# Masked softmax rows: scale and bias from two VectorE instructions with per-row scalars in place of one with a tensor as second operand

## The chip, the cores and the metric

The kernel runs on one core of one Trainium2 chip. The metric is the device time of one execution in microseconds (us), as the median of a few runs. The engines are TensorE (PE, its weight loads shown apart as PEld), VectorE (DVE), ScalarE (ACT), GpSimd (POOL) and SyncE (SP), which issues the DMAs. Each runs its own instructions in order, and they wait for one another by semaphores.

## The reference

Three layers follow one another: a hashed attention of 16 heads (2 batches of 8), a mixer with an MLP, and a routed attention with four experts. The change lies in the first. There each query sees the keys of its own bucket alone:

```python
mask = q_bucket[:, :, :, None] == k_bucket[:, :, None, :]
scores = scale * np.matmul(q, k.transpose(0, 1, 3, 2))
scores = np.where(mask, scores, -1000000000.0)
scores = scores - np.max(scores, axis=-1, keepdims=True)
attn = np.exp(scores)
attn = attn / (np.sum(attn, axis=-1, keepdims=True) + 1e-09)
return np.matmul(attn, v).astype(np.float32)
```

A row whose bucket holds no key comes out uniform: all its scores are the same large negative number.

## The kernel before, in words

Sequence length is 768 and head size 64, so the queries of a head make six row tiles of 128 rows, numbered j = 0 to 5, each with 768 scores. The mask is built into the score product: twelve rows of hash bits times a large number stand under the 64 rows of q and k, so a score of a wrong bucket comes out hugely negative. For one row tile the work goes round four engines:

- TensorE: `scores` (L330 and L331, four matmuls into one of two PSUM slots, so that the scores of tile j wait until the exponential of tile j-2 is done);
- VectorE: `row_max` (L501, the negated row maximum), then `scale_and_bias` (L509). From the maximum m of a row it makes a scale (1 if -m is under BIG/2, else 0) and a bias (-m, or 0). With scale 0 and bias 0 a wholly masked row gets exp(0) everywhere, so it is uniform. L509 does both in one instruction: a column of ones and the negated maximum stand side by side in a tile `row`, and the comparison, read twice, is multiplied by those two columns;
- ScalarE: `exp` (L425) reads the scores with that scale and bias and leaves the row sums through a second small instruction (the accumulator read) that signals that the tile is done;
- TensorE: `transposes` (L344, six of them in two halves c = 0 and c = 1), whose results ScalarE (L434, half 0) and VectorE (`turn`, L517, half 1) copy from PSUM. The next tile's transposes wait for those copies. Then the value products (L359) and the `fold` (L370).

The order on each engine is written by hand, in a function `head` for each engine. TensorE interleaves two heads: scores 0 of head h, transposes 4 of head h-1, the hash product of head h+1 (L309), scores 1, transposes 5 of h-1, scores 2, half of the value products of h-1, transposes 0, scores 3, scores 4, transposes 1, the other half, transposes 2, scores 5, fold, transposes 3. VectorE follows with the row factors (maximum, then scale and bias) in the same order, the copies between them, the normalisation of head h-2 (L543) after the first and the hash bits of head h+1 (L527) after the second copy. GpSimd meanwhile prepares the next head's operands: it scales q (L617), rounds k (L625), splits k (L632) and splits q (L640), each with operands in SBUF, each 1.5 to 1.8 us long; rounding k waits for scores 5 of the head before, splitting q for ScalarE's rounding.

Heads 0, 1, 14 and 15 are written out; heads 2 to 13 run in a hardware loop of two heads a turn, so the even heads 4 to 12 begin at the loop's branch back. GpSimd has nothing more to prepare after the operands of head 15. Behind the heads come mixer, MLP and second attention, where this change touches nothing.

Of the kernel before, what the change touches and what calls it, by code (L numbers as in the profile page):

```python
# [17 lines left out]
ALU = mybir.AluOpType  # L18
ACT = mybir.ActivationFunctionType
AXIS = mybir.AxisListType  # L20
# [5 lines left out]
P = 128  # L26
# [3 lines left out]
QT = S // P  # L30
HALF = S // 2
# [3 lines left out]
BIG = 2.0 ** 31  # L35
# [98 lines left out]
def hashed_attention(nc, mix, mlp, heads_home, early_pt, load_mixer, load_mlp_weights, mixer_in, u_s, v_rep, v_hhll, g_hlhl, part, qk_2, v_n, proj_2, con, psS, psT, psO, X):  # L134
# [13 lines left out]
    with ExitStack() as ctx:  # L148
        def sb(name, shape, dt=F32):
            return ctx.enter_context(nc.sbuf_tensor(name, shape, dt))  # L150

        def sem(name):
            return ctx.enter_context(nc.semaphore(name))
# [7 lines left out]
        mlp_home.append(sb("u_full", [P, DT, TOK]))  # L161
        sb("pt_rest", [P, QT * S - (4 + DT) * TOK])
        o_t = sb("o_t", [P, HALF])
        row = sb("one_and_negmax", [P, 2, QT, 2])
        scale_bias = sb("scale_bias", [P, 2, QT, 2])
        sums = sb("sums", [P, 2, QT])
        sums_eps = sb("sums_eps", [P, 2, QT])
# [25 lines left out]
        bias_ready = sem("bias_ready")  # L193
# [36 lines left out]
        def exists(h):  # L230

            return not isinstance(h, int) or 0 <= h < LAST
# [24 lines left out]
        with nc.Block() as block:  # L257
# [238 lines left out]
            def _(dve):  # L496
                def row_max(h, p, j):
                    if not exists(h):
                        return
                    dve.wait_ge(scores_ready, 6 * h + j + 1)  # L500
                    nc.vector.tensor_reduce(row[:, p, j, 1:2], psS[:, j % 2, :, 0:HALF], AXIS.XY,  # L501
                                            ALU.max, negate=True).then_inc(rowmax_ready, 1)

                def scale_and_bias(h, p, j):

                    if not exists(h):
                        return
                    dve.wait_ge(rowmax_ready, 6 * h + j + 1)
                    nc.vector.scalar_tensor_tensor(out=scale_bias[:, p, j, :], in0=row[:, p, j, 1:2].to_broadcast([P, 2]),  # L509
                                                   scalar=BIG / 2, in1=row[:, p, j, :], op0=ALU.is_lt,  # L510
                                                   op1=ALU.mult).then_inc(bias_ready, 1)

                def turn(h, p, j):
                    if not exists(h):
# [5 lines left out]
                def make_bits(h, p):  # L520

                    if not exists(h):
                        return
                    dve.wait_ge(hashed, h + 1)
                    if low_bound(h, 1):
                        dve.wait_ge(bits_placed, 64 * h)
                    nc.vector.tensor_scalar(bits[:], psO[:, 1, 0:HALF], least[:], factor[:],  # L527
                                            ALU.is_ge, ALU.mult).then_inc(bits_made, 1)
# [19 lines left out]
                def prologue():  # L548

                    dve.wait_ge(proj_in, 16)  # L550
                    nc.vector.tensor_scalar(pj[:, NB:2 * NB], pj[:, 0:NB], -1.0, None, ALU.mult).then_inc(negated, 1)
                    nc.vector.tensor_scalar(pj[:, R:R + NB], pj[:, R + NB:R + 2 * NB], -1.0, None, ALU.mult
                                            ).then_inc(negated, 1)
                    nc.vector.memset(row[:], 1.0)
                    nc.vector.memset(least[:], 0.0)
                    nc.vector.memset(factor[:], 0.0).then_inc(cleared, 1)
                    dve.wait_ge(cleared, 1)
                    for c in range(2):
                        nc.vector.memset(least[c * D + R:c * D + R + 2 * NB, :], TINY)
                        nc.vector.memset(factor[c * D:c * D + 2 * NB, :], -1.0)  # L560
                        nc.vector.memset(factor[c * D + R:c * D + R + 2 * NB, :], BIG).then_inc(cleared, 1)
                    dve.wait_ge(cleared, 3)
                    for c in range(2):
                        nc.vector.memset(least[c * D:c * D + NB, :], TINY)
                        nc.vector.memset(least[c * D + R:c * D + R + NB, :], 0.0)
                        nc.vector.memset(factor[c * D:c * D + NB, :], 1.0)
                        nc.vector.memset(factor[c * D + R:c * D + R + NB, :], -BIG).then_inc(cleared, 1)
                    dve.wait_ge(cleared, 5)
                    make_bits(0, 0)
                    dve.wait_ge(bits_made, 1)  # L570
                    nc.vector.tensor_copy(k_lb[0][D:KB, 0:HALF], bits[R:R + 2 * NB, :]).then_inc(bits_placed, 16)
                    dve.wait_ge(raw_in[0], 16)
                    dve.wait_ge(first_k_rounded, 1)
                    nc.vector.tensor_tensor(k_lb[0][0:D, :], raw[0][0:D, S:2 * S], k_hh[0][0:D, :].bitcast(F32),
                                            ALU.subtract).then_inc(first_k_split, 1)

                def row_factors(h, p, j):
                    row_max(h, p, j)
                    scale_and_bias(h, p, j)

                def head(h, p):
# [18 lines left out]
                    turn(h, p, 3)  # L600

                run_heads(dve, prologue, head, LAST + 2)
                dve.wait_ge(g_rounded, 1)
                split_mix(nc, 0, psS, g_hlhl).then_inc(g_split, 1)
# [1093 lines left out]
def build(nc, qk_2, v_n, proj_2, U, V, w1, w2, w_gate, wq, wk, wv, wo, out):  # L1698
    with ExitStack() as ctx:
# [72 lines left out]
        def run_mlp(ctx, home, u_split):  # L1772
            return channel_mlp(nc, ctx, home, u_split, w1_raw, w2_raw, w_in, wvg_raw, wvg_h, wvg_l, wvg_in, v_ready,
                               load_expert_weights, con, psS, psT, x_h, x_l, x_h, x_l, parts)

        hashed_attention(nc, mix, run_mlp, heads_home, early_pt, load_mixer, load_mlp_weights, mixer_in, u_s, v_rep, v_hhll, g_hlhl, part,
                         qk_2, v_n, proj_2, con, psS, psT, psO, X)
        mixer.close()
# [46 lines left out]
```

## Time and profile before

| what | value |
|---|---|
| median of 3 runs (lowest, highest) | 683.03 us (683.0, 684.14) |
| the profiled execution's own time | 684.01 us |
| its span in the profile | 681.8 us |
| PE busy | 660.0 us, 97% |
| DVE busy | 362.5 us, 53% |
| ACT busy | 383.2 us, 56% |
| POOL busy | 276.0 us, 40% |

The rows below come from the one profiled execution. Busy matmuls are pipelined and their ends are modelled, so 97% doesn't mean that TensorE is at its peak: where it stands still is read from the starts of its weight loads. An idle time in brackets names who ended it; idle time of an engine that is not the bottleneck costs nothing by itself.

### The profile page before, as it was taken

How to read it: one execution, taken by the hardware profiler on the slowest of the kernel's cores; microseconds unless marked ns; L12 is line 12 of the kernel's file. 1: busy time of each engine (PE TensorE's matmuls, PEld its weight loads, DVE VectorE, ACT ScalarE, POOL GpSimd, SP SyncE). 2: the span in 40 equal slices, each digit the busy share in tenths (PEclk: the TensorE clock that was granted, in tenths of full speed). 3: DMA queues.
4: the chain of work that ended last, by engine and by line, in shares of the span. 5: the costliest groups of instructions: out<-in, count | busy, mean ns of one | idle time of the engine just before them, and what ended most of it. 6: DMA issues, size and time to landing. Idle time of an engine off the chain costs nothing. (4 is left out here: it accounts for less than half of the span.)

```text
span 681.8 us, 11479 instructions
## 1 busy us (share of the span) xinstructions
PE 660.0 (97%) x3722; PEld 523.5 (77%) x3722; DVE 362.5 (53%) x728; ACT 383.2 (56%) x786; POOL 276.0 (40%) x225
## 2 busy tenths in 40 slices
PE   6999999999999999999999999999999989999987
PEld 4676767777676658888888888888888978788866
DVE  6788888888887754111141111411114768885582
ACT  5777777777778655333343333433335567676674
POOL 6445345354452025444564445654444013332120
PEclk9899999999999999999999999999999999999999
DMA  4223212232120893000000000000000000000102
GB/s 154 66 78 104 63 63 65 68 107 70 63 65 19 232 315 81 0 0 0 1 0 0 0 0 0 0 0 0 0 0 31 2 1 1 1 1 32 62 1 92
DMA packets 26921, 31.33 MB, mean 46 GB/s; under 512 B 9664, under 2 KB 20880, under 8 KB 26896
## 3 DMA queue, kind: packets, MB, share of 16 engines
q1 hardware_dynamic: 26896, 31.01, 14.4%
q8 instruction: 14, 0.23, 0.1%
q14 instruction: 11, 0.09, 0.0%
HBM read 26.75 MB, written 3.15 MB: 44 GB/s over the span
## 5 line engine op out<-in xcount | busy, mean ns | idle before, releaser
L889 DVE SCALAR_TENSOR_TENSOR hid_l<-psT,hid_h 128x512 fp32r<-128x512 f32 x48 | 33.2, 692 | 207.0 <-ACT hid_h L869 207.0
L425 ACT ACTIVATE probs<-psS,scale_bias 128x768 f32<-128x768 f32 x96 | 95.1, 991 | 41.2 <-DVE scale_bias L509 41.1
L920 POOL TENSOR_TENSOR w_l<-w_raw,w_h 128x512 fp32r<-128x512 f32 x48 | 61.7, 1285 | 95.6 <-ACT w_h L858 95.6
L501 DVE TENSOR_REDUCE one_and_negmax<-psS 128x1 f32<-128x768 f32 x96 | 91.5, 953 | 7.7 <-PE psS L331 6.5
L344 PE MATMUL psT<-ident,probs 128*128 128x128 f32 x576 | 83.6, 279 | 2.8 <-ACT w_raw L434 1.2
L344 PEld LDWEIGHTS psT<-ident,probs 128*128 128x128 f32 x576 | 66.5, 142 | 25.6 <-issue 11.3
L869 ACT ACTIVATE hid_h<-psT 128x512 fp32r<-128x512 f32 x48 | 28.8, 600 | 93.7 <-PE psT L819 93.7
L925 POOL TENSOR_TENSOR w_l<-w_raw,w_h 128x512 fp32r<-128x512 f32 x48 | 61.9, 1289 | 34.2 <-ACT w_h L862 34.2
L819 PE MATMUL psT<-x_h,w_h 128*128 x192 | 74.8, 390 | 0.1
L819 PE MATMUL psT<-x_h,w_l 128*128 x192 | 74.7, 389 | 0.0
L833 PE MATMUL psS<-hid_h,w_h 128*128 128x512 f32 x192 | 74.7, 389 | 0.0
L833 PE MATMUL psS<-hid_l,w_h 128*128 128x512 f32 x192 | 74.7, 389 | 0.0
L833 PE MATMUL psS<-hid_h,w_l 128*128 128x512 f32 x192 | 74.7, 389 | 0.0
L819 PE MATMUL psT<-x_l,w_h 128*128 x192 | 74.7, 389 | 0.0
L330 PE MATMUL psS<-k_hh,q_lh 128*128 128x384 f32 x192 | 72.8, 379 | 1.9 <-ACT probs L425 1.9
L862 ACT ACTIVATE w_h<-w_raw 128x512 fp32r (+1 forms) x48 | 30.3, 631 | 72.3 <-PE psS L833 72.3
L331 PE MATMUL psS<-k_lb,q_hb 76*128 76x384 f32 x192 | 65.6, 342 | 0.0
L640 POOL TENSOR_TENSOR q_lh<-q,q_hb 64x768 fp32r<-64x768 f32 x16 | 29.4, 1836 | 59.2 <-ACT q_hb L449 59.1
L330 PEld LDWEIGHTS psS<-k_hh,q_lh 128*128 128x128 f32 x192 | 36.7, 191 | 13.4 <-issue 10.0
L1664 POOL TENSOR_TENSOR ek_hh<-ek_hh,one 64x384 fp32r<-64x384 f32 x14 | 11.5, 823 | 79.7 <-DVE ek_ll L988 79.7
L819 PEld LDWEIGHTS psT<-x_h,w_h 128*128 128x128 f32 x192 | 36.1, 188 | 7.8 <-issue 0.3
L833 PEld LDWEIGHTS psS<-hid_l,w_h 128*128 128x128 f32 x192 | 36.1, 188 | 7.6
(188 smaller groups left out, 1425.0 us busy)
## 6 DMA issues: line engine op xcount, KB each, us to landing
raw<-qk SPq DMA_DIRECT2D x15, 768.0 KB, 4.5
w_raw<-w SPq DMA_DIRECT2D x16, 256.0 KB, 6.4
w_raw<-w SPq DMA_DIRECT2D x4, 1024.0 KB, 8.6
raw_v<-v_n SPq DMA_DIRECT2D x16, 192.0 KB, 2.3
out<-wqk_raw SPq DMA_DIRECT2D x11, 256.0 KB, 2.0
raw<-qk SPq DMA_DIRECT2D x2, 384.0 KB, 3.3
q_hb<-bits SPq DMA_DIRECT2D x30, 18.0 KB
k_lb<-bits SPq DMA_DIRECT2D x30, 18.0 KB
```

Source lines behind the costliest of these rows:

```text
L330: nc.tensor.matmul(psS[:, slot, c, 0:HALF], q_lh[p][:, q], k_hh[p][:, k], start=True, stop=False)
L331: last = nc.tensor.matmul(psS[:, slot, c, 0:HALF], q_hb[p][0:KB, q], k_lb[p][0:KB, k], start=False, stop=True)
L344: last = nc.tensor.transpose(psT[:, c, n * P:(n + 1) * P], probs[j % 3][:, kt * P:(kt + 1) * P], con["ident"][:])
L425: nc.scalar.activation(probs[j % 3][:].rearrange("p (c n) -> p c n", c=2), psS[:, j % 2, :, 0:HALF], ACT.Exp, bias=scale_bias[:, p, j, 1:2 ...
L501: nc.vector.tensor_reduce(row[:, p, j, 1:2], psS[:, j % 2, :, 0:HALF], AXIS.XY, ALU.max, negate=True).then_inc(rowmax_ready, 1)
L640: nc.gpsimd.tensor_tensor(q_lh[p][0:D, :], q8[:], q_hb[p][0:D, :].bitcast(F32), ALU.subtract).then_inc(q_split, 1)
L819: last = nc.tensor.matmul(psT[:, s, 0:TOK], w[s][:, dt, :], u[:, dt, tok], start=(dt == 0 and m == 0), stop=(dt == DT - 1 and m == 2))
L833: last = nc.tensor.matmul(y[dt], w[s][:, dt, :], h[s][:], start=(begins and m == 0), stop=(ends and m == 2))
L862: nc.scalar.activation(w2_h[s][:].rearrange("p a b -> p (a b)"), w2_raw[:, f, :], ACT.Copy).then_inc(w2_rounded, 1)
L889: nc.vector.scalar_tensor_tensor(out=hid_l[s][:], in0=psT[:, s, 0:TOK], scalar=0.0, in1=hid_h[s][:].bitcast(F32), op0=ALU.max, op1=ALU.sub ...
L920: nc.gpsimd.tensor_tensor(w1_l[s][:], w1_raw[:, f, :, :], w1_h[s][:].bitcast(F32), ALU.subtract).then_inc(w1_split, 1)
L925: nc.gpsimd.tensor_tensor(w2_l[s][:].rearrange("p a b -> p (a b)"), w2_raw[:, f, :], w2_h[s][:].rearrange("p a b -> p (a b)").bitcast(F32) ...
```

## The change

One instruction with two columns becomes two instructions with one column each. The first compares the negated maximum with BIG/2 and writes the scale. The second compares again, multiplies by the negated maximum as a per-row scalar operand, writes the bias, and signals ScalarE. The column of ones is no longer needed, so its memset goes too. The wait for the row maximum stays, ahead of the first.

```diff
-        row = sb("one_and_negmax", [P, 2, QT, 2])
+        negmax = sb("negmax", [P, 2, QT])
...
-                    nc.vector.tensor_reduce(row[:, p, j, 1:2], psS[:, j % 2, :, 0:HALF], AXIS.XY,
+                    nc.vector.tensor_reduce(negmax[:, p, j:j + 1], psS[:, j % 2, :, 0:HALF], AXIS.XY,
                                             ALU.max, negate=True).then_inc(rowmax_ready, 1)
...
                     dve.wait_ge(rowmax_ready, 6 * h + j + 1)
-                    nc.vector.scalar_tensor_tensor(out=scale_bias[:, p, j, :], in0=row[:, p, j, 1:2].to_broadcast([P, 2]),
-                                                   scalar=BIG / 2, in1=row[:, p, j, :], op0=ALU.is_lt,
-                                                   op1=ALU.mult).then_inc(bias_ready, 1)
+                    least_neg = negmax[:, p, j:j + 1]
+                    nc.vector.tensor_scalar(scale_bias[:, p, j, 0:1], least_neg, BIG / 2, None, ALU.is_lt)
+                    nc.vector.tensor_scalar(scale_bias[:, p, j, 1:2], least_neg, BIG / 2, least_neg, ALU.is_lt,
+                                            ALU.mult).then_inc(bias_ready, 1)
...
-                    nc.vector.memset(row[:], 1.0)
```

Only VectorE's order changes. The first place is the stretch of a head from the maximum of row tile 1 to its tile 2, with the copy of the transposes (L517, L518 in the changed kernel) and the hash bits (L527, L528) between. Before:

```order
L501 TENSOR_REDUCE one_and_negmax<-psS 128x1
L509 SCALAR_TENSOR_TENSOR scale_bias<-one_and_negmax 128x2
L517 COPY pt<-psT 128x3x128
L527 TENSOR_SCALAR bits<-psO,least,factor 128x384
L501 TENSOR_REDUCE one_and_negmax<-psS 128x1
L509 SCALAR_TENSOR_TENSOR scale_bias<-one_and_negmax 128x2
```

The same stretch of VectorE's program in the changed kernel:

```order
L501 TENSOR_REDUCE negmax<-psS 128x1
L510 TENSOR_SCALAR scale_bias<-negmax 128x1
L511 TENSOR_SCALAR scale_bias<-negmax 128x1
L518 COPY pt<-psT 128x3x128
L528 TENSOR_SCALAR bits<-psO,least,factor 128x384
L501 TENSOR_REDUCE negmax<-psS 128x1
L510 TENSOR_SCALAR scale_bias<-negmax 128x1
L511 TENSOR_SCALAR scale_bias<-negmax 128x1
```

Two instructions stand where one stood, twice in this stretch, and the copy and the bits move back by one place each.

The second place is the end of a head: row tile 5, the copy of transposes 3 (here in the tile that is called w_raw), and tile 0 of the next head. VectorE before:

```order
L501 TENSOR_REDUCE one_and_negmax<-psS 128x1
L509 SCALAR_TENSOR_TENSOR scale_bias<-one_and_negmax 128x2
L517 COPY w_raw<-psT 128x3x128
L501 TENSOR_REDUCE one_and_negmax<-psS 128x1
L509 SCALAR_TENSOR_TENSOR scale_bias<-one_and_negmax 128x2
```

And in the changed kernel:

```order
L501 TENSOR_REDUCE negmax<-psS 128x1
L510 TENSOR_SCALAR scale_bias<-negmax 128x1
L511 TENSOR_SCALAR scale_bias<-negmax 128x1
L518 COPY w_raw<-psT 128x3x128
L501 TENSOR_REDUCE negmax<-psS 128x1
L510 TENSOR_SCALAR scale_bias<-negmax 128x1
L511 TENSOR_SCALAR scale_bias<-negmax 128x1
```

The copy that TensorE's transposes 4 wait for now stands behind two small instructions instead of one.

## Rows read from the trace of the kernel before

**Rows 1.** page, the groups of instructions: ScalarE's exponential and what it waited for
```profile
L425 ACT ACTIVATE probs<-psS,scale_bias 128x768 f32<-128x768 f32 x96 | 95.1, 991 | 41.2 <-DVE scale_bias L509 41.1
```

**Rows 2.** Windows view, heads 2 to 14: busy PE, PEld, DVE, ACT, POOL, then clock
```profile
37.00:223.00 186.00, 185.53 (x1188) 130.96 (x1187) 155.25 (x289) 141.35 (x274) 83.44 (x51) 1.00 0.22 71
```

**Rows 3.** Source view, line 509: ns min/median/max of its 96 instructions
```profile
L509 DVE SCALAR_TENSOR_TENSOR scale_bias<-one_and_negmax x96: 160/162/664, 11.2 to 236.5; 128x2 f32<-128x2 f32 x96
```

**Rows 4.** Waits view, heads 2 to 14: who waited for whom, total us, times, longest
```profile
PEld psT L344 <- DVE w_raw L517: 1.8, 6, 0.3
PEld psT L344 <- DVE pt L517: 0.6, 2, 0.3
```

**Rows 5.** Timeline, head 13 into 14: start, us, engine, line, operation
```profile
207.68 1.47 POOL L625 TENSOR_TENSOR k_hh<-raw,one 128x768 fp32r<-128x768 f32 x1 [3.39 <-PE psS L331]
...
208.62 0.54 DVE L509 SCALAR_TENSOR_TENSOR scale_bias<-one_and_negmax 128x2 f32<-128x2 f32 x1
...
208.96 0.43 PEld L344 LDWEIGHTS psT<-ident,probs 128*128 128x128 f32 x3
209.08 0.55 DVE L517 COPY pt<-psT 128x384 f32<-128x384 f32 x1
...
209.68 0.31 PEld L344 LDWEIGHTS psT<-ident,probs 128*128 128x128 f32 x3 [0.29 <-DVE pt L517]
```

**Rows 6.** Timeline, head 14 into 15, where GpSimd has no work left
```profile
222.90 0.16 DVE L509 SCALAR_TENSOR_TENSOR scale_bias<-one_and_negmax 128x2 f32<-128x2 f32 x1
222.98 0.55 DVE L517 COPY w_raw<-psT 128x384 f32<-128x384 f32 x1
...
223.23 0.76 PEld L344 LDWEIGHTS psT<-ident,probs 128*128 128x128 f32 x6
...
224.23 0.19 PEld L330 LDWEIGHTS psS<-k_hh,q_lh 128*128 128x128 f32 x1 [0.24 <-ACT probs L425]
```

**Rows 7.** Timeline, TensorE's transposes at the start of head 8, a loop turn
```profile
123.53 0.81 PEld L344 LDWEIGHTS psT<-ident,probs 128*128 128x128 f32 x6
```

**Rows 8.** Timeline, head 13, from the scores of row tile 1 to those of 4
```profile
196.68 0.19 PEld L330 LDWEIGHTS psS<-k_hh,q_lh 128*128 128x128 f32 x1 [0.60 <-issue]
...
197.69 0.96 DVE L501 TENSOR_REDUCE one_and_negmax<-psS 128x1 f32<-128x768 f32 x1
...
198.69 0.16 DVE L509 SCALAR_TENSOR_TENSOR scale_bias<-one_and_negmax 128x2 f32<-128x2 f32 x1
...
200.82 0.16 DVE L509 SCALAR_TENSOR_TENSOR scale_bias<-one_and_negmax 128x2 f32<-128x2 f32 x1
...
201.91 0.19 ACT L425 ACTIVATION_READ_ACCUMULATOR probs<-psS,scale_bias 128x1 f32 x1
...
202.29 0.19 PEld L330 LDWEIGHTS psS<-k_hh,q_lh 128*128 128x128 f32 x1
```

**Rows 9.** Grouped lines by form, VectorE to 250 us: busy us and mean ns of one
```profile
L517 DVE COPY pt<-psT 128x384 f32<-128x384 f32 x48 | 26.4, 551 | 16.6 <-PE psT L344 16.6
L527 DVE TENSOR_SCALAR bits<-psO,least,factor 128x384 f32<-128x384 f32 x16 | 10.7, 669 | 1.5 <-PE psO L309 1.5
```

**Rows 10.** Timeline, VectorE: two instructions of an immediate scalar with no wait between
```profile
3.40 0.17 DVE L551 TENSOR_SCALAR pj<-pj 128x6 f32<-128x6 f32 x1 [0.54 <-PEq L96]
3.48 0.17 DVE L552 TENSOR_SCALAR pj<-pj 128x6 f32<-128x6 f32 x1
```

**Rows 11.** Timeline, head 0: per-row scalars under a GpSimd instruction
```profile
5.86 1.81 POOL L640 TENSOR_TENSOR q_lh<-q,q_hb 64x768 fp32r<-64x768 f32 x1
...
6.63 0.68 DVE L527 TENSOR_SCALAR bits<-psO,least,factor 128x384 f32<-128x384 f32 x1 [1.53 <-PE psO L309]
```

**Rows 12.** Timeline, head 0: row tile 1's factors
```profile
12.96 0.57 DVE L509 SCALAR_TENSOR_TENSOR scale_bias<-one_and_negmax 128x2 f32<-128x2 f32 x1
```

**Rows 13.** Timeline, second attention: an immediate scalar, six columns, under a GpSimd instruction
```profile
653.51 0.40 POOL L1677 TENSOR_TENSOR mixed<-esummed,ergate 128x128 f32<-128x128 f32 x1 [0.85 <-DVE esummed L1591]
...
653.61 0.32 DVE L1576 TENSOR_SCALAR esums_eps<-esums 128x6 f32<-128x6 f32 x1
```

## The prediction

> **What bounds the kernel now.** I read the page's groups first. ScalarE's exponential waited 41.1 us for line 509, the instruction that the change replaces [rows 1]. That looks like a large prize, but ScalarE is not the bottleneck: the windows show TensorE busy in 185.53 of the 186.00 us of heads 2 to 14, at full granted clock [rows 2]. So a wait counts here only where TensorE itself stands still behind it.
>
> The source view of line 509 gives the next clue: 160 ns at least, 162 in the median, 664 at most, for one unchanged shape [rows 3]. The timeline shows why. In head 13 it starts at 208.62, takes 0.54 and ends at 209.16; GpSimd's rounding of k started at 207.68, took 1.47 and ended at 209.15 [rows 5]. The instruction was held until GpSimd was done. In head 14 GpSimd has nothing left to do, and the same instruction takes 0.16 [rows 6]. From its start to that of the copy behind it are 0.46 us when held and 0.08 when not [rows 5, 6]: a hold costs 0.38.
>
> Does TensorE feel it? The waits view has TensorE waiting for that copy 8 times in heads 2 to 14, 2.4 us in all, 0.30 each [rows 4]. These are the starts of heads 2, 3, 5, 7, 9, 11, 13 and 14: transposes 4 stop half-way, from 208.96 on, until the copy ends at 209.63, and go on at 209.68 (0.05 from the end to the wake-up) [rows 5]. Without a hold all six run through [rows 6]. The even heads 4 to 12 start later anyway, at the loop's branch, and there the six take 0.81 against 0.76, so only 0.05 of the hold is left [rows 6, 7]. Of the 41.1 us, at most 2.4 and 5 x 0.05 lie on TensorE's path in these heads.
>
> A second chain has to be read with it, since VectorE is nearly full between row tiles 1 and 2. Scores 1 start at 196.68, the maximum follows at 197.69, scale and bias (not held) at 198.69, then copy, bits, the next maximum, scale and bias at 200.82, the exponential, and its accumulator read ends at 201.91 + 0.19 = 202.10. Scores 4 need that PSUM slot and start at 202.29 [rows 8]. With the wake-up of 0.05 the slack is 0.14 us. Whatever VectorE takes longer there, twice per head, eats this slack first and then stops TensorE.
>
> **What the pair costs.** The first new instruction has an immediate scalar. Such a one on 128x6 takes 0.17, and the next one starts 0.08 behind its start [rows 10]; that is also the 0.08 between an unheld line 509 and its copy [rows 6], so one column will be near 0.16. The second has a per-row scalar as well. The bits instruction has two of them and takes 669 ns, where a copy of the same 384 columns from PSUM takes 551 [rows 9]: 0.118 for two. One costs between nothing (if its read hides behind the first instruction) and 0.12 (if two are read side by side); I take half, 0.06, since reading them one after the other fits the number best. So the pair ends 0.08 + 0.16 + 0.06 = 0.30 after its start, against 0.16 now, and everything behind it on VectorE and ScalarE is late by e = 0.14 where line 509 was not held. The bounds of e are 0.08 and 0.20.
>
> Is the pair still held? In head 0 the bits instruction, with two per-row scalars in SBUF and its tensor in PSUM, ran from 6.63 to 7.31 wholly under a GpSimd instruction (5.86 to 7.67) in 0.68, its usual time [rows 9, 11]. So the reads of per-row scalars do not collide. Line 509 reads two tensors from SBUF; the pair reads one. I take it as not held. (The Trainium skill, "SBUF — State Buffer", section "Who interferes with whom", says the same of instructions with at most one SBUF input outside the modes that use both ports, and that the loser of a collision blocks for the whole instruction; rows 5 agree with the blocking. Its page "VectorE: DVE Perf Modes", section "Rules for kernel authors", speaks against the change: it wants fewer instructions in a chain, whatever the semaphores. By it the pair loses everywhere; by the rows it loses only where line 509 was free.)
>
> **The sum, with e = 0.14.**
> - Turn between heads, 8 times: the hold of 0.38 goes and 0.14 comes, a gain of 0.24, which fits into TensorE's 0.30: 1.92 us. What is late next is the same copy, by 0.06.
> - The five loop turns: 0.05 each, 0.25; the rest of the hold is hidden by the branch.
> - Scores 4 in heads 1 to 14: two pairs add 0.28, the slack takes 0.14, TensorE waits 0.14: 14 x 0.14 = 1.96 lost. This is new waiting. Behind scores 4 TensorE's queue holds transposes 1, value products, transposes 2 and scores 5, and all are late with it.
> - Row tile 3 is held too, but before the change TensorE waits for nothing from it, so I count nothing.
> - Tile 0 is held in every head; scores 2, which wait for its exponential, are not on the long chain, so nothing. If that cover went, its 0.38 less 0.14 could only be gained.
> - Head 15 has no hold now, and TensorE waits there for the last exponential of head 14 [rows 6]. Two pairs lie in that chain up to the mixer: 0.28 lost.
> - Head 0: nothing of another head covers it. Tile 1's factors are held for 0.57 against 0.16 [rows 3, 12], and the exponential, scores 3 and all that follow wait: 0.41 - 0.14 = 0.27 gained. Its tile 5 is held like the others, 0.24: together 0.5.
> - The memset: off the path, nothing. No DMA moves and no semaphore is added, so SP's queue and GpSimd's order stay as they are; GpSimd's instructions get no earlier except with the head itself.
>
> Gain 1.92 + 0.25 + 0.5 - 1.96 - 0.28 = 0.43 us. The profiled execution would go from 684.01 to 683.6; it lies 0.98 above the median of 683.03, to which I apply the same 0.43: 682.6.
>
> The sum hangs on e. Per 0.01 us of e it moves by (8 + 28 + 2 + 2) x 0.01 = 0.4 us; it changes sign at e = 0.15.
>
> **Rivals.**
> - *The pair is cheap, e = 0.08* (the per-row scalar hides behind the first instruction). For it: the two overlap by half in rows 10. Against it: the bits instruction starts just as early behind its copy and still takes 0.12 longer. Then 8 x 0.30 + 0.25 + 0.6 - 14 x 0.02 - 0.16 = 2.8 gained: 680.2.
> - *The scalar costs all of 0.12, e = 0.20.* For it: a single read would look the same in the bits instruction if two go together. Then 8 x 0.18 + 0.25 + 0.4 - 14 x 0.26 - 0.40 = -1.95: 685.0.
> - *The pair is held as well* (the slower one, and the case in which the change doesn't do what it should). In the second attention an instruction with one SBUF tensor of six columns and an immediate started at 653.61 under a GpSimd instruction that ended at 653.91, and took 0.32 where the same shape takes 0.17 when free, ending at 653.93 [rows 10, 13]. So this kind can be held too. If a single column is treated like six, every hold stays and e comes on top: 14 turns x 0.14 + 1.96 + 0.28 + head 0 with three held tiles in line, 0.42 = 4.6 lost: 687.7. If only the second of the pair is held, the turns stay as today and 1.96 + 0.28 are lost: 685.3. It decides the sign as soon as one of the two is held. Against it: one column can't be shared out between two ports as six can. [...]
>
> **How the numbers follow.** A measurement of this kernel tells about 0.2%, 1.4 us, from no change. My case, e from 0.12 to 0.16, spans 1.2 gained to 0.4 lost; with errors of the small terms I give it 0.50, of which 0.38 within 0.2%, 0.10 faster and 0.02 slower. The cheap pair gets 0.18, the dear scalar 0.13, the held pair 0.19 in its two forms. So faster 0.28, same 0.38, slower 0.34. The range goes from just above the cheap pair's 680.2 (its e may also lie between) to above 685.3 and short of 687.7: 680.5 to 686.0.
>
> **What would show it.** Right: lines 510 and 511 with one duration each, near 0.16 and 0.22, and no long tail under GpSimd's instructions; the copy behind them 0.22 after the start of the first; TensorE's waits for that copy down from 0.30 to under 0.1; and a new wait of TensorE at scores 4 for ScalarE's exponential, some 0.14 in each head. If line 511 takes 0.16 or 0.28, the first or second rival holds. A maximum of 0.5 or more on line 510 is the third. No new wait at scores 4 would make my largest loss wrong.

## The result and the profile after

The median is 679.51 us (679.42 to 681.69, 6 runs) against 685.61 us of the kernel before (683.0 to 687.98, 6 runs): a ratio of 0.9923, with a 95% interval of 0.9896 to 0.995. The forecast of 682.6 and its range from 680.5 are missed on the good side. Since a part of the executions of either kernel has a stretch in head 0 at half of TensorE's clock, I compare below only those at full clock from end to end: 682.61 to 683.45 before (33 of 71 in three later series, median 682.86), 679.42 to 680.47 after, four of five under 679.54. The change itself is worth 3.2 us from lowest to lowest, 3.4 between the medians of these. That the rest of the 6.1 is the clock's is likely but not shown, since those six runs before have no clock on record.

The page, ScalarE's exponential and what it waited for (busy us, mean ns, idle before). ScalarE still waits 32.1 us, which again says nothing of TensorE:

```profile
L425 ACT ACTIVATE probs<-psS,scale_bias 128x768 f32<-128x768 f32 x96 | 95.2, 991 | 32.2 <-DVE scale_bias L511 32.1
```

The source view of the two new instructions (ns min/median/max). Where the one instruction ran from 160 to 664 [rows 3], these have one duration each. The per-row scalar costs 0.05, the pair is never held:

```profile
L510 DVE TENSOR_SCALAR scale_bias<-negmax x96: 153/154/155, 12.3 to 234.3; 128x1 f32<-128x1 f32 x96
L511 DVE TENSOR_SCALAR scale_bias<-negmax x96: 201/204/206, 12.4 to 234.3; 128x1 f32<-128x1 f32 x96
```

The timeline of head 13 into 14, as in [rows 5] (start, us, engine, line, operation; the copy is now L518). The pair runs wholly under GpSimd's rounding of k, and TensorE's six transposes run through:

```profile
205.61 1.47 POOL L625 TENSOR_TENSOR k_hh<-raw,one 128x768 fp32r<-128x768 f32 x1 [3.30 <-PE psS L331]
...
206.56 0.15 DVE L510 TENSOR_SCALAR scale_bias<-negmax 128x1 f32<-128x1 f32 x1
206.63 0.20 DVE L511 TENSOR_SCALAR scale_bias<-negmax 128x1 f32<-128x1 f32 x1
...
206.75 0.55 DVE L518 COPY pt<-psT 128x384 f32<-128x384 f32 x1
...
206.89 0.77 PEld L344 LDWEIGHTS psT<-ident,probs 128*128 128x128 f32 x6
```

From the start of the pair to that of the copy are 0.19 (held 0.46, not held 0.08 [rows 5, 6]); the factors are ready 0.27 after the start (0.16 before where not held). So e, what the pair adds where nothing was held, is 0.11 here, not 0.14.

The waits view of TensorE's weight loads from 35 to 221 us (total, times, longest). Both rows of [rows 4] are gone, and no wait for ScalarE has come in their place:

```profile
PEld psO L359 <- issue: 24.0, 130, 0.3
PEld psT L344 <- issue: 16.1, 27, 0.6
PEld psS L330 <- issue: 7.8, 13, 0.6
PEld psO L309 <- issue: 2.2, 13, 0.2
```

The starts of the scores, head by head, close the sum of the two profiles. From scores 0 of head 2 to scores 0 of head 15 it went from 185.59 to 182.67 us:

| piece | predicted, us | measured, us |
|---|---|---|
| heads 0 and 1, from the first row maximum to scores 0 of head 2 | -0.5 | -0.50 |
| 8 turns between heads, scores 0 to scores 1 | -1.92 | -2.10 |
| 5 loop turns, scores 0 to scores 1 | -0.25 | -0.19 |
| 5 loop turns, scores 5 of the head before to scores 0 | 0 | -0.73 |
| scores 1 to scores 5 (14 heads predicted, 13 measured) | +1.96 | +0.12 |
| head 15, scores 0 to the first matmul of the MLP | +0.28 | +0.20 |

These measured pieces add up to -3.2 (the other starts of scores 0 hold -0.02 more), like the 3.2 us at full clock. The first is the least sure: both profiled executions run 3.41 us of it at half clock, and one of the 14 heads of the row on scores 1 to 5, head 1, lies in it. The two profiled executions differ by less, 684.01 to 681.69, because the first row maximum of the one after starts at 11.35 and not at 10.26. That is a race in head 0, which the experiment e6 takes out.

### The profile page after: what moved, and what is told of

The parts are those of the page before. It is cut to its first block and busy times, and to the rows that moved or that the text cites. A ratio compares the mean times of both kernels' runs of the same rounds, so it can differ in the third digit from the quotient of the medians.

```text
span 679.5 us, 11574 instructions
## 1 busy us (share of the span) xinstructions
PE 658.0 (97%) x3722; PEld 523.3 (77%) x3722; DVE 357.3 (53%) x823; ACT 383.1 (56%) x786; POOL 275.8 (41%) x225
## 5 line engine op out<-in xcount | busy, mean ns | idle before, releaser
L425 ACT ACTIVATE probs<-psS,scale_bias 128x768 f32<-128x768 f32 x96 | 95.2, 991 | 32.2 <-DVE scale_bias L511 32.1
L501 DVE TENSOR_REDUCE negmax<-psS 128x1 f32<-128x768 f32 x96 | 91.6, 954 | 10.7 <-PE psS L331 9.1
L344 PE MATMUL psT<-ident,probs 128*128 128x128 f32 x576 | 81.8, 278 | 2.1 <-ACT w_raw L434 1.2
L330 PE MATMUL psS<-k_hh,q_lh 128*128 128x384 f32 x192 | 72.8, 379 | 2.4 <-ACT probs L425 1.6
L331 PE MATMUL psS<-k_lb,q_hb 76*128 76x384 f32 x192 | 65.6, 342 | 0.0
L330 PEld LDWEIGHTS psS<-k_hh,q_lh 128*128 128x128 f32 x192 | 36.7, 191 | 13.9 <-issue 9.8
L819 PEld LDWEIGHTS psT<-x_h,w_l 128*128 128x128 f32 x192 | 36.1, 188 | 7.6
```

What stands on the lines that cost most here:

```text
L330: nc.tensor.matmul(psS[:, slot, c, 0:HALF], q_lh[p][:, q], k_hh[p][:, k], start=True, stop=False)
L331: last = nc.tensor.matmul(psS[:, slot, c, 0:HALF], q_hb[p][0:KB, q], k_lb[p][0:KB, k], start=False, stop=True)
L344: last = nc.tensor.transpose(psT[:, c, n * P:(n + 1) * P], probs[j % 3][:, kt * P:(kt + 1) * P], con["ident"][:])
L425: nc.scalar.activation(probs[j % 3][:].rearrange("p (c n) -> p c n", c=2), psS[:, j % 2, :, 0:HALF], ACT.Exp, bias=scale_bias[:, p, j, 1:2 ...
L501: nc.vector.tensor_reduce(negmax[:, p, j:j + 1], psS[:, j % 2, :, 0:HALF], AXIS.XY, ALU.max, negate=True).then_inc(rowmax_ready, 1)
L819: last = nc.tensor.matmul(psT[:, s, 0:TOK], w[s][:, dt, :], u[:, dt, tok], start=(dt == 0 and m == 0), stop=(dt == DT - 1 and m == 2))
```

## Experiments

Theory A: the change removes holds by GpSimd at row tiles 5, 3 and 0, and a pair where nothing was held costs next to nothing. Rival B is the prediction's own: pairs at tiles 1 and 2 make scores 4 late. The other rivals stand in the expectations. In the kernels that mix both forms the pair is L511 and L512, the one instruction L515.

**Pair at row tile 5 alone** (e1).

```diff
+                    if j in (5,):
+                        least_neg = row[:, p, j, 1:2]
+                        nc.vector.tensor_scalar(scale_bias[:, p, j, 0:1], least_neg, BIG / 2, None, ALU.is_lt)
+                        nc.vector.tensor_scalar(scale_bias[:, p, j, 1:2], least_neg, BIG / 2, least_neg, ALU.is_lt,
+                                                ALU.mult).then_inc(bias_ready, 1)
+                        return
                     nc.vector.scalar_tensor_tensor(out=scale_bias[:, p, j, :], in0=row[:, p, j, 1:2].to_broadcast([P, 2]),
```

> Of the change only row tile 5: its scale and bias come from the two instructions, tiles 0 to 4 keep the one. Theory A (from the trace of the change: holds matter at tile 5 through the transposes and at tile 3 through the loop's branch): TensorE's waits for the copy half-way in transposes 4 fall from 0.30 to under 0.1, the even heads' scores 0 still start 1.94 us after scores 5, as before; 2.3 to 3.0 us faster than the kernel before, that is some 0.7 us short of the change. Rival B (the sum of the prediction: tile 3 gives nothing, the pairs at tiles 1 and 2 cost 2 us): faster by 2.3, and so faster than the change, which should then keep under 1 us of it.

Measured: 681.5 us (681.36 to 683.66, 12 runs), ratio 0.9966 [0.995, 0.9981]; 681.36 to 681.75 at full clock, 1.3 less than before. The turns gain what they gain in the change (2.11), but the even heads of the loop still start scores 0 at 1.91 to 1.94 after scores 5. Both theories had expected 2.3 or more. What is missing is lost elsewhere: in heads 2, 3, 5, 7, 9, 11, 13 and 14 scores 4 now start 5.77 to 5.79 after scores 1, where it was 5.61 or 5.62. The timeline of head 13 shows why, VectorE and GpSimd, with TensorE's first weight load of scores 1:

```profile
192.77 1.81 POOL L638 TENSOR_TENSOR k_lb<-raw,k_hh 64x768 fp32r<-64x768 f32 x1
...
193.87 0.73 DVE L515 SCALAR_TENSOR_TENSOR scale_bias<-one_and_negmax 128x2 f32<-128x2 f32 x1
194.24 0.19 PEld L330 LDWEIGHTS psS<-k_hh,q_lh 128*128 128x128 f32 x1 [0.60 <-issue]
...
194.53 0.55 DVE L523 COPY w_raw<-psT 128x384 f32<-128x384 f32 x1
194.99 0.54 DVE L549 TENSOR_TENSOR X<-psO,rinv 128x384 f32 x1
195.46 0.94 DVE L501 TENSOR_REDUCE one_and_negmax<-psS 128x1 f32<-128x768 f32 x1
```

Row tile 0's factors are held until GpSimd's split of k ends (194.58). When GpSimd gets there is set by scores 5 of the head before, so a quicker tile 5 only makes the hold longer: 0.73, where the kernel before has 0.52 at the same place:

```profile
196.25 0.52 DVE L509 SCALAR_TENSOR_TENSOR scale_bias<-one_and_negmax 128x2 f32<-128x2 f32 x1
```

VectorE goes through copy and normalisation without a gap and is late for the row maximum of tile 1: 1.22 after the start of scores 1 (194.24), where it was 1.01 [rows 8].

**Pair at row tile 3 alone** (e2): as e1 with `if j in (3,)`.

> Of the change only row tile 3. Theory A: ScalarE finishes its copy of transposes 2 earlier by about 0.3, TensorE's sequencer reaches the loop's branch earlier, and the even heads 4 to 12 start their scores 0 about 1.80 us after scores 5 in place of 1.94; if the copy half-way in transposes 4 then sets the time (it is still held through tile 5) nothing of it is kept, otherwise up to 0.7 us. Rival B: nothing anywhere, the distance stays 1.94.

Measured: 683.38 us (682.46 to 687.35, 12 runs), ratio 0.9998 [0.9982, 1.0015]. Scores 0 of the even loop heads come 1.83 to 1.87 after scores 5 in place of 1.93 to 1.96 (0.51 in five heads), and the half-way stop of their transposes 4 grows by the same 0.51. Tile 3 alone gives nothing, because tile 5 takes it back.

**Pair at the held tiles 0, 3 and 5** (e3): as e1 with `if j in (0, 3, 5)`.

> The two instructions at row tiles 0, 3 and 5, which GpSimd held, and the one instruction at 1, 2 and 4, which it did not. Theory A: the pairs at 1 and 2 cost TensorE next to nothing, because what scores 4 wait is hidden by matmuls still in the array; so within 0.5 us of the change, 3 to 4 us faster than before. Rival B: the waits at scores 4 were real and cost some 1 to 2 us; then 1 to 2 us faster than the change.

Measured: 680.05 us (679.49 to 680.14, 5 runs), ratio 0.9938 [0.9916, 0.9959]. Two heads take 28.09 us, with the whole change 28.11, before 28.55. So pairs at tiles 1, 2 and 4 cost 0.02 in two heads when the others are there, and Rival B falls.

**Pair at tiles 1 and 2 alone** (e8), where nothing was held: the prediction's largest term by itself. As e1 with `if j in (1, 2)`.

> The pair at row tiles 1 and 2 alone, where the one instruction was not held; the other tiles keep it. This is the term of the prediction that went wrong, by itself. Theory A (the slack ahead of scores 4 is not 0.14 but 0.20, since their weight load is issued 0.06 before TensorE can use it, and two pairs add 2 x 0.10 = 0.20): scores 1 to scores 4 5.61 -> 5.68, scores 4 to scores 5 0.05 shorter, two heads still 28.55 us, undisturbed runs 682.6 to 682.9 as before the change. Rival B (the prediction's: what comes after the slack is kept): 0.06 to 0.14 lost in each of 14 heads, two heads 28.67 to 28.83, 683.5 to 684.6.

Measured: 682.91 us (682.69 to 685.88, 12 runs), ratio 0.999 [0.9971, 1.0009]; 682.69 to 682.94 at full clock, before 682.79 to 683.15 beside it. Scores 4 come 5.67 to 5.68 after scores 1 (5.61 before), scores 5 after another 4.26 to 4.28 (4.31 to 4.33 before). Nothing is lost, so Rival B falls here too. Where the 0.06 goes can be seen in head 13: first the kernel before, then the whole change (where tiles 1 and 2 have the pair too), TensorE's matmuls (PE) and weight loads (PEld) at the end of scores 3 (L331) and the begin of scores 4 (L330):

```profile
202.29 0.34 PE L331 MATMUL psS<-k_lb,q_hb 76*128 76x384 f32 x1
...
202.46 0.34 PE L330 MATMUL psS<-k_hh,q_lh 128*128 128x384 f32 x1
```

```profile
200.04 0.19 ACT L425 ACTIVATION_READ_ACCUMULATOR probs<-psS,scale_bias 128x1 f32 x1
...
200.21 0.34 PE L331 MATMUL psS<-k_lb,q_hb 76*128 76x384 f32 x1
200.28 0.19 PEld L330 LDWEIGHTS psS<-k_hh,q_lh 128*128 128x128 f32 x1
200.39 0.34 PE L330 MATMUL psS<-k_hh,q_lh 128*128 128x384 f32 x1
```

The weight load of scores 4 waits for the accumulator read (200.04 + 0.19 + 0.05 = 200.28) and starts 0.07 after the matmul ahead of it; before, it started together with that matmul, at 202.29 [rows 8]. But the matmul that uses the weights starts 0.18 after the one ahead, before 0.17. The weight load had 0.06 of its own to spare.

**A third instruction** (e5): is the cover used up?

```diff
                     nc.vector.tensor_scalar(scale_bias[:, p, j, 0:1], least_neg, BIG / 2, None, ALU.is_lt)
+                    nc.vector.tensor_scalar(spare[:, p, j:j + 1], least_neg, BIG / 2, None, ALU.is_lt)
```

> The change with a third one-column instruction between the two, whose output nothing reads: the factors come 0.07 us later in every row tile. Theory A (slack ahead of scores 4 just used up): two thirds in the chain cost 0.14 in each of 14 heads, 2.0; 8 turns between heads 0.07 each, 0.57; head 15 0.14; head 0 0.14 to 0.2: 2.9 in all, 682.3 against the change's 679.45 (682.0 to 682.7), scores 1 to scores 5 from 9.95 to 10.09 in every head. Rival D (scores 4 wait for nothing on VectorE, the slack is far larger): only the turns, head 15 and head 0, 0.9: 680.4, and scores 1 to scores 5 stay at 9.95.

Measured: 682.83 us (681.79 to 684.55, 12 runs), ratio to the kernel before 0.9978 [0.9963, 0.9993]; at full clock five runs of 681.79 to 682.07 and three of 682.75 to 682.93. Scores 1 to scores 4 go from 5.68 to 5.79 or 5.80 and nothing is given back. The waits view, where lines 330 and 425 are now 331 and 426, has a row that the change itself does not have:

```profile
PEld psS L331 <- ACT probs L426: 2.2, 13, 0.2
```

The exponential of tile 2 ends 0.12 later, 0.06 for each of two tiles, and the time grows by 2.4 (679.4 to 681.8): 0.4 us per 0.01, which is the prediction's slope. The cover ends where the change stands. Rival D falls.

**Pair at tiles 0 and 5** (e_tiles05): what tile 0 gives, and what is left for tile 3. As e1 with `if j in (0, 5)`.

> The pair at row tiles 0 and 5 alone. Theory A (three holds count: tile 5's in the turn, tile 0's only once tile 5's is gone, tile 3's in the loop's turns): against the pair at tile 5 alone the odd heads' scores 1 to scores 4 go back from 5.78 to 5.61, 7 x 0.16 = 1.1; scores 0 of the even loop heads stay 1.91 to 1.94 after scores 5, since tile 3 is held still; two heads 28.24 us, 680.2 to 680.5. Rival E (tile 0's hold has no part in it, as the prediction had it): 5.78 stays, two heads 28.40, 681.4.

Measured: 681.54 us (680.2 to 682.16, 8 runs), ratio 0.9957 [0.994, 0.9974]; at full clock 680.2, 680.23 and 680.85, against 681.36 or more with tile 5 alone. Scores 4 are back at 5.62 after scores 1 in the odd heads, and scores 0 of the even loop heads still 1.90 to 1.96 after scores 5. So tile 0 is worth 1.2 once tile 5's hold is gone, and tile 3 the last 0.7. Rival E falls. How tile 3 reaches the loop's turn: ScalarE into head 8, first before, then after, with TensorE's first weight loads of scores 5 and of scores 0 (L330).

```profile
118.63 0.99 ACT L425 ACTIVATE probs<-psS,scale_bias 128x768 f32<-128x768 f32 x1 [0.92 <-DVE scale_bias L509]
...
120.96 0.19 PEld L330 LDWEIGHTS psS<-k_hh,q_lh 128*128 128x128 f32 x1
...
121.32 0.50 ACT L434 ACTIVATE pt<-psT 128x384 f32<-128x384 f32 x1
...
122.90 0.19 PEld L330 LDWEIGHTS psS<-k_hh,q_lh 128*128 128x128 f32 x1 [0.21 <-issue]
```

```profile
117.56 0.99 ACT L425 ACTIVATE probs<-psS,scale_bias 128x768 f32<-128x768 f32 x1 [0.42 <-DVE scale_bias L511]
...
120.22 0.19 PEld L330 LDWEIGHTS psS<-k_hh,q_lh 128*128 128x128 f32 x1
...
120.25 0.51 ACT L434 ACTIVATE pt<-psT 128x384 f32<-128x384 f32 x1
...
122.01 0.19 PEld L330 LDWEIGHTS psS<-k_hh,q_lh 128*128 128x128 f32 x1
```

The exponential of tile 3 waits 0.42 for its factors, not 0.92. ScalarE has no gap behind it, so its copy of transposes 2, which transposes 3 wait for, ends earlier: 0.86 after scores 5 start before (120.96), 0.54 after (120.22). TensorE's sequencer stands at that wait and only then goes on to the branch (in the kernel before its records have the wait over at 121.86 and the branch from 122.08 to 122.29). Scores 0 start 1.08 after the copy's end before, with 0.21 of idle that the trace gives to "issue", and 1.04 in e_tiles05, where tile 3 is held. With the change they start 1.25 after it, and the view shows no idle. The branch has not gone out of the way altogether: scores 0 still come 1.79 to 1.82 after scores 5 in the loop's turns, and 1.69 or 1.70 in the turns without a branch. In these five turns TensorE's record of the branch lasts 0.21 to 0.24. Why the sequencer takes 0.44 from the wait's end to the branch here, and 0.22 before, no run shows.

**The bias alone from two tensors in SBUF** (e4): the second instruction as one column of the old kind.

```diff
-                    nc.vector.tensor_scalar(scale_bias[:, p, j, 1:2], least_neg, BIG / 2, least_neg, ALU.is_lt, ALU.mult)
+                    nc.vector.scalar_tensor_tensor(out=scale_bias[:, p, j, 1:2], in0=least_neg, scalar=BIG / 2, in1=least_neg, ...)
```

> As the change, but the second instruction reads two tensors from SBUF again (scalar_tensor_tensor on one column, the negated maximum as both tensors). Theory A: it is held by GpSimd at tiles 0, 3 and 5 up to the end of GpSimd's instruction, some 0.5 us, and all of the gain goes: within 1 us of the kernel before, or slower. Rival C (the gain comes from shorter or narrower instructions and not from the hold): it takes 0.16 to 0.2 us everywhere and keeps the 3 us.

Measured: 704.65 us (704.25 to 705.55, 5 runs), ratio 1.0304 [1.0282, 1.0327]. The source view and the timeline of head 1, row tile 2:

```profile
L511 DVE SCALAR_TENSOR_TENSOR scale_bias<-negmax x96: 148/168/1811, 11.5 to 257.4; 128x1 f32<-128x1 f32 x96
```

```profile
28.77 0.15 DVE L510 TENSOR_SCALAR scale_bias<-negmax 128x1 f32<-128x1 f32 x1
28.80 1.82 POOL L640 TENSOR_TENSOR q_lh<-q,q_hb 64x768 fp32r<-64x768 f32 x1 [4.15 <-ACT q_hb L449]
28.84 1.80 DVE L511 SCALAR_TENSOR_TENSOR scale_bias<-negmax 128x1 f32<-128x1 f32 x1
```

With two tensors even a single column is held: it takes about 0.45 at tiles 0 and 5, though not at tile 3. So Rival C falls, and the shape is not what counts. What differs is that the second operand is read as a tensor; the instruction's form changes with it, and no run separates the two. The size of the loss was not foreseen by any theory: at tile 2 the instruction starts 0.04 behind GpSimd's split of q and takes 1.80, in heads 1 to 14. TensorE's weight loads of scores 4 wait for it by way of the exponential (waits view, 30 to 240 us):

```profile
PEld psS L330 <- ACT probs L425: 22.4, 14, 1.6
```

That is the loss at full clock: 704.25 against 682.61, lowest to lowest, 21.6 us. In the kernel before the one instruction wins that race narrowly; it starts at 200.82 [rows 8], the split of q just behind it:

```profile
200.84 1.85 POOL L640 TENSOR_TENSOR q_lh<-q,q_hb 64x768 fp32r<-64x768 f32 x1 [4.08 <-ACT q_hb L449]
```

**The race in head 0** (e6): the change, and

```diff
                 def head(h, p):
+                    if isinstance(h, int) and h == 0:
+                        pool.wait_ge(first_k_split, 1)
                     scale_q(h + 1, 1 - p)
```

> The change, and in head 0 GpSimd's scaling of q of head 1 waits until VectorE has split k of head 0 (two tensors in SBUF each; in the profile of the change GpSimd started 0.1 us sooner and the split took 2.22 us, in that of before 0.95). Theory A (whoever starts first holds the other, and which it is changes from run to run): the split takes 0.95, the first row maximum starts near 10.3 in place of 11.35, scores 0 of head 2 at 35.6 to 36.0 at full clock; the time is that of the change's shorter runs, 679.3 to 679.6, without one at 680.4. Rival F (that 1.1 us in the profile has no part in the time, or is the clock's): the range of the change's runs, 679.4 to 680.5, stays.

Measured: 679.65 us (679.52 to 680.91, 6 runs), ratio to the kernel before 0.9939 [0.9919, 0.996]; 679.52 to 679.68 at full clock. The timelines of head 0: the change, then with the wait.

```profile
7.88 1.46 POOL L617 TENSOR_TENSOR q<-raw,eighth 64x768 f32<-64x768 f32 x1
...
7.99 2.22 DVE L574 TENSOR_TENSOR k_lb<-raw,k_hh 64x768 fp32r<-64x768 f32 x1
...
11.35 0.96 DVE L501 TENSOR_REDUCE negmax<-psS 128x1 f32<-128x768 f32 x1 [1.14 <-PE psS L331]
```

```profile
7.93 0.95 DVE L574 TENSOR_TENSOR k_lb<-raw,k_hh 64x768 fp32r<-64x768 f32 x1
...
8.96 1.46 POOL L617 TENSOR_TENSOR q<-raw,eighth 64x768 f32<-64x768 f32 x1 [1.27 <-DVE k_lb L574]
...
10.25 0.96 DVE L501 TENSOR_REDUCE negmax<-psS 128x1 f32<-128x768 f32 x1 [1.37 <-PE psS L331]
```

When GpSimd starts first, VectorE's split of k takes 2.22 in place of 0.95 and the first row maximum comes 1.1 late. That fits the two groups of times in e3 (679.5 and 680.1) and e5 (681.9 and 682.8), whose profiles show the lost race and belong to the longer one; but the groups lie 0.6 and 0.9 apart, not 1.1. With the wait none of the four runs at full clock is in a longer group, which is too few to show that it is gone, and the shorter times are not beaten. Scores 0 of head 2 start at 35.28, sooner than the 35.6 to 36.0 expected. Rival F is weakened by this and not settled.

**The same wait in the kernel before** (e7).

> The kernel before, and only GpSimd's scaling of q of head 1 in head 0 behind VectorE's split of k of head 0. Theory A (in the kernel before the split mostly starts first by itself): 682.6 to 682.9 at full clock, no change, split 0.95 in the profile. Rival H (part of the 3.2 us between the kernels at full clock is this race, which before loses more often): 681.7 to 682.2.

Measured: 683.11 us (682.98 to 684.69, 12 runs), ratio 0.9988 [0.997, 1.0006]; 682.98 to 683.43 at full clock, before 682.76 to 683.32 beside it. No gain, so the 3.2 us hold nothing of this race, and Rival H falls.

**Pair at 0, 3 and 5 with that wait** (e9): e3 and e6 together.

> What the runs so far point to: the pair at the held row tiles 0, 3 and 5 alone, one instruction elsewhere, and GpSimd's scaling of q of head 1 behind VectorE's split of k of head 0. Theory A (pairs at 1, 2 and 4 are covered, so leaving them out gives nothing but 0.02 per two heads): 679.4 to 679.6 at full clock, as with pairs everywhere, two heads 28.09 us. Rival G (a pair at an unheld tile costs its 0.10 somewhere after all, most of all at tile 4 and in head 15): 678.5 to 679.2.

Measured: 681.06 us (679.77 to 681.98, 12 runs), ratio 0.9947 [0.9928, 0.9966], but only two runs at full clock, 679.77 and 680.09, both above the expected 679.4 to 679.6, the second as long as e3's longer group although the race is taken out; in its profile tile 1's factors in head 0 are held for 0.77. Rival G falls: no run comes near 679.2. No version here beats pairs at every row tile, as the change has them.

## Why the prediction was wrong

The mechanism was right: line 509 was held by GpSimd, the pair is not, and TensorE felt it at the turns between heads. Those eight turns (1.92 predicted, 2.10 measured), head 0 (0.5, 0.50 with the half-clock stretch in both profiles) and head 15 (0.28, 0.20) came out. The pair's durations, 0.154 and 0.204 for 0.16 and 0.22, refute "the pair is held as well". The Trainium skill, "Advanced Engine Details and Errata", section "Mode Summary", wants an even count, or an odd one over one, for the mode that uses both ports; none of the 96 one-column instructions of either line was held, which agrees. The Trainium skill's rule to keep the count of operations down ("VectorE: DVE Perf Modes", section "Rules for kernel authors") does not hold here: 95 more VectorE instructions, 3.2 us less.

Three steps failed. The first two together are why 1.96 was to be lost at scores 4, where 0.12 was measured.

- "So the pair ends 0.08 + 0.16 + 0.06 = 0.30 after its start", and so e = 0.14. This term was mis-sized: the second instruction starts 0.07 behind the first and takes 0.204, so the pair ends after 0.27. From scores 1 to the end of tile 2's accumulator read it went from 5.43 to 5.63, 0.195 for two pairs in place of 0.28, so e is 0.10 in that chain. By the prediction's own slope, 0.4 us per 0.01, e = 0.10 makes its sum 2.0 and the time 681.0, inside its range. The cheap pair, e = 0.08 and 680.2, came nearest in time, but not for its reason: line 511 takes 0.05 longer than line 510, so the per-row scalar is not hidden.
- "With the wake-up of 0.05 the slack is 0.14 us." I ended the slack at the start of scores 4's weight load, which is 0.06 ahead of where TensorE needs it; so it is 0.20. With 0.14, e = 0.10 would still have cost 14 x 0.06 = 0.84. That two pairs add 0.195 and the slack is 0.20 is chance. The sum's 0.4 us per 0.01 of e holds only above e = 0.10 (e5); below, scores 4 cost nothing.
- "Row tile 3 is held too, but before the change TensorE waits for nothing from it", and "the rest of the hold is hidden by the branch". I took the start of the loop's turn as fixed; it followed ScalarE's copy, and tile 3's hold delayed that copy. It gave 0.73 beside the 0.19 of the transposes, but only together with tile 5 (e2 alone: nothing). No rival had this term. "Tile 0 is held in every head; ... nothing" was true of the kernel before; with tile 5 free and tile 0 still held it would have cost 1.2, as e_tiles05 against e1 shows.

With 0.12 for 1.96 and 0.73 more, the prediction's sum of 0.43 becomes 3.0, near the 3.2 found. What stays open is why some executions get a half-clock stretch in head 0 and some don't; no experiment here was aimed at it.

## What to carry to other kernels

Slack ahead of a matmul ends where its matmul would start late, not where its weight load does: read the PE rows beside the weight loads before pricing a wait. Holds in one chain cover one another, so price them together, since a hold that costs nothing today is the next limit once the first is gone. A small instruction with two SBUF inputs beside a busy GpSimd is worth trying as two that read one each, where its engine has room (VectorE was 53% busy) for the 0.1 us more.

## What the runs showed that I had not expected

- One per-row scalar adds 0.05 to a one-column instruction (0.204 against 0.154); the two on 384 columns had added 0.118 [rows 9].
- Losing a start by 0.04 cost the whole of the other instruction: 1.80 at tile 2 in e4, 21.6 us in all.
- The granted clock in head 0. In the profiles where it falls, it is at half for 3.41 us (before, after, e9) or 6.8 us (e7, e_tiles05). The windows view (us, then busy time of PE, PEld, DVE, ACT and POOL, granted clock, DMA share, GB/s) of the kernel before, and of e6 in the same stretch:

```profile
18.88:22.29 3.41, 3.07 (x13) 3.00 (x14) 1.34 (x4) 1.68 (x4) 0.25 (x2) 0.50 0.82 274
```

```profile
18.88:22.29 3.41, 3.27 (x23) 2.94 (x23) 2.24 (x7) 2.21 (x5) 1.58 (x2) 1.00 0.67 235
```

At 1.2 GHz TensorE gets 13 matmuls through where it gets 23 at 2.4 GHz. Executions of the kernel before with a mean clock of 0.997 took 683.64 to 686.02 us, 0.8 to 3.2 more than the median at full clock, 682.86; TensorE had been busy 12.76 of the 18.88 us ahead of it in the kernel before, 12.01 in e6, which kept its clock. By so little a difference in one pair of runs nothing is shown on the cause.
